# Three early blocks of the expert stage, scatters and splits in turn, and selection products for the last two blocks

## What was changed

The first part concerns the start of the expert stage. The scatters signal three semaphores instead of one: turns 0 and 1 together, turn 2, turn 3. Blocks 0 and 1 are loaded when turns 0 and 1 have landed, and block 2 when turn 2 has too, if the count of rows of expert 0 so far fills the block; if not, they wait for all. Block 0 runs through both its products before the lists are needed. In turns 2 and 3 GpSimd splits a chunk of expert 1 after each two scatters, in an order of chunks (2, 3, ... 15, 0, 1) that overwrites only rows of `x_rows` that have been sent.

The second part concerns the first group of the last products (2 tiles). Its gathers wait for 41 of the 43 blocks; a row that lies in one of the last two blocks is fetched as a row of zeros. What the last two blocks hold for these 256 tokens is added on TensorE: `y_sb` times a matrix of weights (`late_to`, from comparisons on VectorE), accumulated with the mixed rows times the identity. GpSimd splits the last matrix's chunks from the end of the last block on.

```diff
...
+EARLY_TURNS = 2
+EARLY_SENT = 2 * TURN_FROM[EARLY_TURNS]
+MID_SENT = 2 * TURNS[EARLY_TURNS]
+EARLY_BLOCKS = 3
 BLOCKS = (2 * TOKENS + EXPERTS * (P - 1)) // P
 LISTED = BLOCKS + 2
+LATE_BLOCKS = 2
+FIRST_LATE = BLOCKS - LATE_BLOCKS
+LATE_ROW = (FIRST_LATE + 1) * P
...
-                sp.dma_start(w_raw[:, n % RING, :], wall[n // CHUNKS, :, (n % CHUNKS) * CHUNK:
-                             (n % CHUNKS + 1) * CHUNK]).then_inc(w_in[n % RING], 16)
+                c = n if n < CHUNKS else second_chunk(n - CHUNKS)
+                sp.dma_start(w_raw[:, n % RING, :], wall[n // CHUNKS, :, c * CHUNK:(c + 1) * CHUNK]
+                             ).then_inc(w_in[n % RING], 16)
...
+            sp.wait_ge(x_sent_early, 16 * EARLY_SENT)
+            sp.sem_inc(early_landed, 1)
+            for n in range(CHUNKS + RING, CHUNKS + RING + 2):
+                load_w(n)
+            sp.wait_ge(x_sent_mid, 16 * MID_SENT)
+            sp.sem_inc(mid_landed, 1)
+            for n in range(CHUNKS + RING + 2, CHUNKS + RING + 4):
+                load_w(n)
+            sp.wait_ge(x_sent_late, 16 * (2 * TILES - EARLY_SENT - MID_SENT))
+            sp.sem_inc(early_landed, 1)
+            sp.sem_inc(mid_landed, 1)
+            for n in range(CHUNKS + RING + 4, 2 * CHUNKS):
...
-                        in_=x_rows[:, tile, :], in_offset=None).then_inc(x_sent, 16)
+                        in_=x_rows[:, tile, :], in_offset=None).then_inc(
+                            x_sent_early if turn < EARLY_TURNS else
+                            x_sent_mid if turn == EARLY_TURNS else x_sent_late, 16)
...
+                    elif turn >= EARLY_TURNS:
+                        if n == CHUNKS:
+                            pool.wait_ge(x_sent_early, 16 * EARLY_SENT)
+                        split_next(1, n - CHUNKS, second_chunk(n - CHUNKS), 2 * STAGE)
+                        n += 1
...
-            pool.wait_ge(x_sent, 16 * 2 * TILES)
-            for c in range(CHUNKS):
-                split_next(1, c, 2 * STAGE)
+            pool.wait_ge(x_sent_mid, 16 * MID_SENT)
+            pool.wait_ge(x_sent_late, 16 * (2 * TILES - EARLY_SENT - MID_SENT))
+            for c in range(n - CHUNKS, CHUNKS):
+                split_next(1, c, second_chunk(c), 2 * STAGE)
...
+            def gather(t, rows):
...
-                        out=y_in[:, t % YRING, k, :], out_offset=None, in_=y_blocks[:, :],
+                        out=y_in[:, t % YRING, k, :], out_offset=None, in_=y_blocks[0:rows, :],
...
-            pool.wait_ge(y_out, 16 * BLOCKS)
+            pool.wait_ge(y_zeroed, 16)
+            pool.wait_ge(y_out, 16 * FIRST_LATE)
             pool.wait_ge(y_listed, 1)
             for t in range(OUTS[0]):
-                gather(t)
+                gather(t, LATE_ROW)
             done = OUTS[0]
+            pool.wait_ge(blocks_done, BLOCKS)
             for c in range(CHUNKS):
-                split_next(EXPERTS + 1, c, 2 * STAGE)
+                split_next(EXPERTS + 1, c, c, 2 * STAGE)
                 if c + 1 in MIX_AT:
-                    gather(done)
+                    if done == OUTS[0]:
+                        pool.wait_ge(y_out, 16 * BLOCKS)
+                    gather(done, (BLOCKS + 1) * P)
...
+            def turn_late():
+                pe.wait_ge(late_listed, 1)
+                for b in range(LATE_BLOCKS):
+                    for tile in range(OUTS[0]):
+                        mm = pe.transpose(ps[:, FIRST_BANKS[0], (b * OUTS[0] + tile) * P:(b * OUTS[0] + tile + 1) * P],
+                                          late_from[:, tile, b * P:(b + 1) * P], ident[:, :])
+                mm.then_inc(late_turned, 1)
+            def first_rows(k):
+                return ps[:, FIRST_BANKS[k // 2], k % 2 * GSIZE[0]:(k % 2 + 1) * GSIZE[0]]
+            def add_late(late):
+                for k in range(KD):
+                    if late and k % 2 == 0:
+                        if k == 0:
+                            pe.wait_ge(y_copied, BLOCKS)
+                        else:
+                            pe.wait_ge(last_y_copied, 1)
+                    mm = pe.matmul(first_rows(k), y_sb[:, k * P:(k + 1) * P], late_to[:, late, :],
+                                   start=not late and k % 2 == 0, stop=True, skip_group_check=True)
+                    if late and k % 2 == 1:
+                        mm.then_inc(first_summed, 1)
+                if not late:
+                    mm.then_inc(late_added, 1)
+            def add_mixed(tile):
+                pe.wait_ge(x2_made, tile + 1)
+                for k in range(KD):
+                    mm = pe.matmul(first_rows(k)[:, tile * P:(tile + 1) * P], x2[:, tile, k * P:(k + 1) * P], ident[:, :],
+                                   start=False, stop=True, skip_group_check=True)
+                mm.then_inc(x2_turned, 1)
+            def down(b, expert, first, last=False):
...
+                    if first and k == KF // 2:
+                        turn_rows(b + 1)
+                    if last and k == KF // 2:
+                        pe.wait_ge(y_copied, FIRST_LATE + 1)
+                        pe.wait_ge(late_copied, 1)
+                        add_late(0)
+                    if last and k == KF - 2:
+                        for tile in range(OUTS[0]):
+                            add_mixed(tile)
...
-            pe.wait_ge(lists_ready, 1)
             turn_rows(0)
             up(0, 0)
-            turn_rows(1)
             turn_h(0)
+            down(0, 0, True)
+            pe.wait_ge(lists_ready, 1)
             up(1, expert_of(1))
             turn_rows(2)
-            down(0, 0, True)
             turn_h(1)
-            with pe.Fori(2, BLOCKS) as b:
+            for b in range(2, LISTED_BY):
+                up(b, expert_of(b))
+                turn_rows(b + 1)
+                down(b - 1, expert_of(b - 1), False)
+                if b == LISTED_BY - 1:
+                    turn_late()
+                turn_h(b)
+            with pe.Fori(LISTED_BY, BLOCKS) as b:
                 up(b, expert_of(b))
                 turn_rows(b + 1)
                 down(b - 1, expert_of(b - 1), False)
                 turn_h(b)
-            down(BLOCKS - 1, EXPERTS - 1, False)
+            down(BLOCKS - 1, EXPERTS - 1, False, True)
+            add_late(1)
...
-            act.wait_ge(x_sent, 16 * 2 * TILES)
-            act.dma_start(xs[:, :], x_sorted[0:P, :]).then_inc(xs_in, 16)
+            def load_early(b, landed):
+                row = act.value_load(block_row[0:1, bass.ds(b, 1)], min_val=0, max_val=DUMMY) if b else 0
+                needed = act.value_load(first_needs[0:1, b:b + 1], min_val=1, max_val=2)
+                act.wait_ge(landed, needed)
+                act.dma_start(xs[:, :], x_sorted[bass.ds(row, P), :]).then_inc(xs_in, 16)
+            act.wait_ge(first_known, 2)
+            load_early(0, early_landed)
+            copy_rows(0)
+            relu(0)
+            copy_h(0)
             act.wait_ge(lists_ready, 1)
-            copy_rows(0)
-            load_rows(1)
-            relu(0)
+            load_early(1, early_landed)
             copy_rows(1)
-            load_rows(2)
-            copy_h(0)
-            with act.Fori(1, BLOCKS) as b:
+            act.wait_ge(first_known, 3)
+            load_early(2, mid_landed)
+            relu(1)
+            copy_rows(2)
+            act.wait_ge(early_landed, 2)
+            load_rows(3)
+            store_rows(0)
+            copy_h(1)
+            for b in range(2, LISTED_BY):
                 relu(b)
                 copy_rows(b + 1)
                 load_rows(b + 2)
                 store_rows(b - 1)
                 copy_h(b)
+            act.wait_ge(late_turned, 1)
+            act.activation(late_to[:, :, :].rearrange("p b t -> p (b t)"), ps[:, FIRST_BANKS[0], :],
+                           ACT.Copy).then_inc(late_copied, 1)
+            with act.Fori(LISTED_BY, BLOCKS) as b:
+                relu(b)
+                copy_rows(b + 1)
+                load_rows(b + 2)
+                store_rows(b - 1)
+                copy_h(b)
+            act.wait_ge(last_y_copied, 1)
...
+            for half in range(2):
+                act.wait_ge(first_summed, half + 1)
+                act.activation(x2_hi[:, 2 * half:2 * half + 2, 0:GSIZE[0]],
+                               ps[:, FIRST_BANKS[half], :].rearrange("p (a b) -> p a b", a=2),
+                               ACT.Copy).then_inc(x2_hi_made, 1)
...
+            def need_rows(b):
+                dve.tensor_scalar(first_needs[:, b:b + 1], row_of[0:1, 0:1], float((b + 1) * P), 1.0, ALU.is_lt,
+                                  ALU.add).then_inc(first_known, 1)
...
+            def place_late():
+                late_row = code[:, 0:OUTS[0], :]
+                then(dve.tensor_scalar(late_row, slots_f[:, 0:OUTS[0], :], -float(LATE_ROW), None, ALU.add))
+                for tile in range(OUTS[0]):
+                    for k in range(2):
```

(121 more changed lines are left out.)

52 lines of the change are left out of this document (18 added, 34 removed).

## The computation

```python
k_p = k.reshape(B, H, Sp, 8, D).mean(axis=3)            # q, k, v: 4 x 8 x 576 x 64; Sp = 72
v_p = v.reshape(B, H, Sp, 8, D).mean(axis=3)
scores = np.matmul(q, k_p.transpose(0, 1, 3, 2)) / np.sqrt(D)
attn = softmax(scores)
x = np.matmul(attn, v_p)                                # -> 2304 x 512
noisy = x @ w_gate + log1p(exp(x @ w_noise)) * noise    # 2304 x 8
top2 = np.argpartition(-noisy, 2, axis=1)[:, :2]
top2_w = softmax of the two picked logits
for e in range(8):
    for k in range(2):
        mask = top2[:, k] == e
        h = np.maximum(x[mask] @ w1[e], 0.0)            # 512 -> 1024
        out[mask] += top2_w[mask, k, None] * (h @ w2[e])  # 1024 -> 512
h = out @ w_in                                          # 512 -> 2048
result = np.maximum(0.01 * h, h) @ w_out                # 2048 -> 512
```

## The kernel as it stood

| what | value |
| --- | --- |
| time, median of 3 runs | 1104.15 us (1102.9 to 1104.63) |
| time of the profiled execution | 1103.91 us |
| its span | 1102.2 us |
| TensorE (PE) busy | 1033.5 us, 94% |
| VectorE (DVE) busy | 378.9 us, 34% |
| GpSimd (POOL) busy | 379.6 us, 34% |
| ScalarE (ACT) busy | 272.5 us, 25% |
| one weight chunk on GpSimd, high part / low part | 641 ns / 1294 ns |
| chain that ended last, shares | PE 79%, issue 9%, DVE 7%, POOL 3% |

### One profiled run, no edit

How to read it: one execution, slowest core, us unless ns; L and a number is a source line. 1 busy time by engine, 2 the same in 40 slices (tenths; PEclk the granted TensorE clock), 3 DMA queues, 4 the chain that set the end, 5 groups by cost and what they waited for, 6 DMA issues and landing times.

```text
span 1102.2 us, 16369 instructions
## 1 busy us (share of the span) xinstructions
PE 1033.5 (94%) x5180; PEld 870.6 (79%) x5181; DVE 378.9 (34%) x678; ACT 272.5 (25%) x497; POOL 379.6 (34%) x413
## 2 busy tenths in 40 slices
PE   5988289999999999999999995899999999999998
PEld 4887268888888888888888884788888888888887
DVE  5988542122212221222122212653333333333222
ACT  3443012222222222222222220232222222222222
POOL 3338691280917355371908202950100100000000
PEclk9988589999999999999999997899999999999999
DMA  8945452151524333251514212421101101001000
GB/s 296 337 145 189 178 160 77 57 180 39 171 67 140 97 111 127 80 158 49 173 63 144 95 38 72 147 78 39 39 20 58 39 20 58 20 1 39 1 1 38
DMA packets 53779, 105.75 MB, mean 96 GB/s; under 512 B 7408, under 2 KB 7536, under 8 KB 53744
## 3 DMA queue, kind: packets, MB, share of 16 engines
q1 hardware_dynamic: 35312, 63.33, 18.1%
q10 hardware_dynamic: 12672, 23.07, 6.3%
q0 software_dynamic: 5760, 18.88, 5.1%
HBM read 77.47 MB, written 27.79 MB: 95 GB/s over the span
## 4 chain that ended last, share of the span: by engine, by line
PE 79%; issue 9%; DVE 7%; POOL 3%; DMA 1%; ACT 1%; SPq 0%; POOLq 0%; DVEq 0%; ACTq 0%
PE ps L603 23%; PE ps L605 23%; PE ps L604 23%; PE ps L629 3%; POOL w_split L467 2%; PE ps L561 2%; PE ps L610 1%; PE ps L539 1%; POOL w_split L465 1%; PE ps L671 1%; DVE maxima L906 1%; PE ps L549 1%; DVE x L1149 1%; DVE k_sum L892 1%; DMA k_raw<-in_kT_dram 1%
## 5 line engine op out<-in xcount | busy, mean ns | idle before, releaser
L467 POOL TENSOR_TENSOR w_split<-w_raw,w_split 128x512 fp32r<-128x512 f32 x144 | 186.3, 1294 | 12.0
L465 POOL TENSOR_SCALAR w_split<-w_raw 128x512 fp32r<-128x512 f32 x144 | 92.3, 641 | 226.7 <-PE ps L605 224.7
L603 PE MATMUL ps<-w_split,xs_hi 128*128 (+1 forms) x344 | 138.4, 402 | 3.9 <-DVE xs_lo L1108 3.9
L603 PE MATMUL ps<-w_split,hT_hi 128*128 (+1 forms) x344 | 139.0, 404 | 2.0 <-DVE hT_lo L1115 2.0
L605 PE MATMUL ps<-w_split,hT_lo 128*128 (+1 forms) x344 | 135.4, 394 | 0.0
L605 PE MATMUL ps<-w_split,xs_lo 128*128 (+1 forms) x344 | 134.7, 391 | 0.0
L604 PE MATMUL ps<-w_split,hT_hi 128*128 (+1 forms) x344 | 134.6, 391 | 0.0
L604 PE MATMUL ps<-w_split,xs_hi 128*128 (+1 forms) x344 | 134.6, 391 | 0.0
L492 POOL DMA_INDIRECT y_in<-y_blocks,y_rows x36 | 34.8, 968 | 269.1 <-DVE x L1149 194.8
L603 PE MATMUL ps<-x_hi,w_split 128*128 128x512 f32 (+1 forms) x320 | 120.5, 377 | 1.4 <-DVE x_lo L1157 1.4
L604 PE MATMUL ps<-x_lo,w_split 128*128 128x512 f32 (+1 forms) x320 | 118.8, 371 | 0.0
(11 more groups left out here) (147 smaller groups left out, 1505.3 us busy)
## 6 DMA issues: line engine op xcount, KB each, us to landing
w_raw<-in_wall_dram SPq DMA_DIRECT2D x160, 256.0 KB
xs<-x_sorted ACTq DMA_DIRECT2D x45, 256.0 KB, 2.7
y_blocks<-y_sb ACTq DMA_DIRECT2D x43, 256.0 KB, 2.0
k_raw<-in_kT_dram SPq DMA_DIRECT2D x16, 288.0 KB, 5.5
q_sb<-in_qT_dram SPq DMA_DIRECT2D x18, 256.0 KB, 5.2
v_raw<-in_vT_dram SPq DMA_DIRECT2D x16, 288.0 KB, 5.2
out_dram<-h_sb SPq DMA_DIRECT2D x10, 256.0 KB, 2.0
x_sorted<-zero_rows SPq DMA_DIRECT2D x9, 256.0 KB, 4.1
```

What stands on the lines that cost most here:

```text
L465: pool.tensor_scalar(hi, w_raw[:, a, :], 1.0, 0.0, ALU.mult, ALU.add).then_inc(split_hi, 1)
L467: pool.tensor_tensor(lo, w_raw[:, a, :], hi.bitcast(F32), ALU.subtract).then_inc(split, 1)
L603: pe.matmul(out_ap, lhs_hi, rhs_hi, start=first, stop=False)
```

## Forecast, written ahead of the run

TensorE was taken to bound the kernel from block 0 to the end, so only its two waiting stretches could yield: 1104.2 - 10 (start) - 8 (transition) = 1086. Predicted 1086.5 us, 1081 to 1092 with 8 chances in 10.

## On the chip

The edit saved 1.5% of the run time.

The change made the kernel faster: 1087.99 us median (1086.64 to 1089.44, 4 runs) against 1104.39 us (1102.9 to 1107.57, 4 runs), ratio 0.9851, 95% interval 0.9831 to 0.9872; that is 16.4 us. The profiled execution, which is the slowest of the four, took 1089.44 us with a span of 1087.7 us, 14.5 us less than the span before.

The account below looks back on a forecast made before the run.

Parts of the forecast that it names:

- Start, up to block 1: Start of the expert stage: `up` of block 0 at 126 to 127 us, 15 earlier; `turn_h` of block 1 at 154.
- block 0's own chain: Block 0's `down` directly follows its own ReLU, transposes, copies and split, giving back about 4 us.
- 10 us gained: Start: `turn_h` of block 1 begins at 154 us, at 164.13 before; the 10 us count in full in the sum.
- The interleaved splits: Between the last scatters: seven splits of 1.94 us each put off the last scatter by 14 us and slow VectorE's lists.
- Transition: Last block to last products: 15.8 us shrink to about 4, added work in last `down` costs 3 to 4; net 8 gained.
- The forecast's way to a slower kernel: Start: early blocks must wait for every scatter, block 0 starts 14 us later than before, 1110 us; slower by over 0.2%: 0.03.

## Afterwards

### Why the prediction was right, and where it missed

The prediction gave 1086.5 us (1081 to 1092) for 1104; measured were 1087.99 us, a gain of 16.4 us for the 18 forecast. That the number came so close is in part luck. In the profiled execution the start gave 6.4 us for the 10 forecast and the transition 8.8 for 8, and 0.7 us was lost behind them: 14.5 us. That execution was the slowest of four.

**The main cause.** TensorE waited in two stretches, and the change fills or cuts both. At the start, the first block no longer waits for all 36 scatters: `up` of block 0 began 13.0 us sooner, at 128.57 us, and with that one early load taken back, and all the rest of the change kept, the kernel took 1116.2 us. That is slower than before the change (1105.1 us beside that run), so it is the early load that carries the gain of the start. At the transition, the stretch from the last block's products to the first of the last products fell from 15.8 to 3.6 us; the start's changes alone gave 1097.8 us and left the transition as long as it was (26.4 us from the last block's `turn_h` to the first of the last products, 25.8 before); the transition's alone gave 1099.1 us and shortened that in full, to 17.0 us.

**Start, up to block 1: right in sum, 2 us off at block 0.** The prediction held that the first two turns have landed before TensorE is free, and had `up` of block 0 at 126 to 127 us; it was 128.57. The ranking ended 1.7 us later than before, and the prediction had not counted that the splits put between the scatters also slow VectorE's ranking of the last turn: from the attention's last products to the last ranking product it took 13.9 us, and 12.6 before and again with these splits moved behind the scatters. It held that 4 us go to block 0's own chain and some to slowed lists, with the transposes of block 1's hidden rows (`turn_h`) at 154 us; they came at 154.16.

**Start, for good: the step that failed.** "10 us gained" was taken at block 1 and carried to the end. Only 6.4 us reached the last block. Of the 3.4 us between, the waits and transposes after block 1 explain 2.8. VectorE's list of result rows, which the change moves from block 0 to behind block 1, held up the split of block 3's rows by 1.54 us there, and a wait of 0.8 us for block 2's rows, which the new order of products transposes just ahead of their use, and 0.4 us of transposes of the late weights came on top; the prediction weighed the lists that the expert stage starts from, not this one. With the list cut in two the stretch between the `turn_h` of blocks 1 and 3 fell from 27.9 to 25.6 us. That kernel took 1084.0 us, with an interval that just touches that of the whole change; the rest of its 4 us lies where the cut list is not at work. Half of the 1.54 us is owed to the second part of the change, which lengthens the list: without that part the wait was 0.77 us and the last block was reached 7.5 us sooner than before, not 6.4.

**The interleaved splits: right as a cost, small in the sum.** The seven splits that GpSimd makes between the scatters of the last two turns put off the last scatter by 12.3 us (14 forecast) and slowed VectorE's lists: they were ready at 139.9 us instead of 135.5. Without them the kernel took 1086.6 us, not told apart from 1088.0. The lengthening of a VectorE operation with two inputs in SBUF, from 0.52 to 1.50 us beside a GpSimd split, goes with a copy with one input that went from 0.18 to 1.23 us. The Trainium skill, GPSIMD Engine Reference, section 1 (Specifications), states that the two engines share SBUF interfaces and that VectorE instructions with two SBUF inputs, or in a two-port mode, contend there; for the operation with two inputs the trace agrees.

**Transition: right.** The gap was put at about 4 us (3.6 measured) and the added work inside the last `down` at 3 to 4 us: from the last `turn_h` to the last product of `down` it took 10.0 us before and 13.5 after, so 3.5. The net was 8.8 us for the 8 forecast. In the last products 0.7 us was lost again in the profiled execution, where TensorE waited 2.5 us for the mixed rows of later tiles; other kernels with the same code there waited 0.2 to 1.4 us.

**The forecast's way to a slower kernel: right in direction, did not happen.** It held that if the early blocks had to wait for every scatter, block 0 would start 14 us later than before and the time would be 1110 us. Made to wait, block 0 started 12.9 us later than before and the kernel took 1116.2 us, 6 us more than that forecast. From there to block 1's `turn_h` it lost 6.6 us more against before (29.0 us for 22.4): VectorE's lists then start only after block 0's rows are split, and TensorE waited 5.0 us for VectorE ahead of block 0's `down`.

### What to carry to other kernels

When a stage waits for the last piece of its input, ask what the first blocks really need, give those pieces a semaphore of their own, and check that the count of rows fills the block. Follow the gain past the first block: work that another engine did under the old wait must run somewhere, and where it lands it can hold up the next blocks; here that, the new order of products and the added transposes took back a third of the gain. Cut such work in pieces that fit under one block each. Where a stage's first tiles need only a little from its predecessor's last blocks, that little can be added by products while the bulk is fetched early, at the price of the added products (3.5 us here for 12.2 us of gap).

### What the hardware showed that was not expected

- TensorE's clock after a short wait differs between executions of kernels whose code is the same at that place: after 1.98 us of waiting ahead of the last `down` it fell to 1.2 GHz in the whole change (matmuls of 0.63 us) and stayed at 2.4 GHz with the list cut in two and with the early load taken back (0.39 us), 1.6 us apart at the end of the stretch. After 1.98 to 2.02 us it also fell in the other four traces, the kernel before among them. At another place a wait of 2.39 us left the clock at 1.00, and one of 3.62 us was followed by 5 us at 0.50. The Trainium skill, TensorE: Matmul & The Clock Gate, Part 1, says that the number of slow matmuls with which a kernel starts changes from run to run of one kernel. What these traces show is a like change in mid-kernel, between kernels that have the same code there: about eight slow matmuls or none.
- A VectorE operation on 4 elements in each partition took 1.14 us beside a GpSimd split and 0.16 us in the kernel with the list cut in two, where no split ran beside it; one on 288 elements took 1.43 us and 0.46. So small operations suffer most for their size: with splits under it VectorE's list of blocks was ready 4.4 us later.
- ScalarE began one ReLU 3.2 us after its input was ready, in one of the five experiments (without the splits between the scatters), with no engine of the core named as the cause.
